# First layer's gate as one Mish instruction, token blocks of 512 and one of 256, up one step ahead of down

**Trace summary.** How to read it: one execution, slowest core, us unless ns; L and a number is a source line. 1 busy time by engine, 2 the same in 40 slices (tenths; PEclk the granted TensorE clock), 3 DMA queues, 4 the chain that set the end, 5 groups by cost and what they waited for, 6 DMA issues and landing times.

```text
span 742.8 us, 10922 instructions
## 1 busy us (share of the span) xinstructions
PE 696.2 (94%) x3600; PEld 638.3 (86%) x3600; DVE 559.9 (75%) x1101; ACT 352.5 (47%) x719; POOL 106.3 (14%) x76
## 2 busy tenths in 40 slices
PE   7977656999999999999999999898899999999998
PEld 5755556999999999999999999898788888888886
DVE  1997999988888888888888888999765545464542
ACT  2874522545555554565455456344444344343532
POOL 0353976000000000000000000524700000000000
PEclk9998885999999999999999999999999999999999
DMA  9972323000000000000000000110100000000001
GB/s 284 351 246 86 113 86 113 1 1 1 1 1 0 0 0 0 0 0 0 0 0 0 0 0 0 56 56 27 34 15 29 15 28 14 28 14 28 17 26 43
DMA packets 12536, 31.89 MB, mean 43 GB/s; under 512 B 1760, under 2 KB 3040, under 8 KB 12512
## 3 DMA queue, kind: packets, MB, share of 16 engines
q1 hardware_dynamic: 12512, 31.60, 12.9%
HBM read 26.87 MB, written 4.72 MB: 43 GB/s over the span
## 4 chain that ended last, share of the span: by engine, by line
PE 80%; DVE 10%; issue 7%; ACT 1%; DMA 1%; SPq 0%; DVEq 0%
PE bank L336 21%; PE bank L337 21%; PE bank L338 21%; PE bank L470 4%; PE bank L471 4%; PE bank L472 4%; PE bank L485 2%; DVE cv L743 1%; PE bank L350 1%; DVE yv L736 1%; DVE gb L790 1%; DVE cv L748 1%; DVE ub L779 1%; DMA kvt<-kv_pairs 1%; DVE g_lo L772 1%
## 5 line engine op out<-in xcount | busy, mean ns | idle before, releaser
L336 PE MATMUL bank<-g_hi,wout_hi 128*128 128x384 f32 x380 | 129.4, 341 | 16.6 <-DVE g_lo L772 16.6
L336 PE MATMUL bank<-xs_hi,win_hi 128*128 128x384 f32 x384 | 133.9, 349 | 5.3 <-DVE yv L736 5.3
L337 PE MATMUL bank<-xs_lo,win_hi 128*128 128x384 f32 x384 | 132.0, 344 | 0.0
L338 PE MATMUL bank<-xs_hi,win_lo 128*128 128x384 f32 x384 | 131.6, 343 | 0.0
L337 PE MATMUL bank<-g_lo,wout_hi 128*128 128x384 f32 x380 | 129.0, 339 | 0.0
L338 PE MATMUL bank<-g_hi,wout_lo 128*128 128x384 f32 x380 | 129.0, 339 | 0.0
L572 ACT ACTIVATE eb<-nb,two 128x384 f32<-128x384 f32 x96 | 59.3, 617 | 119.7 <-DVE nb L784 119.7
L336 PEld LDWEIGHTS bank<-g_hi,wout_hi 128*128 128x128 f32 x380 | 72.5, 191 | 18.2 <-issue 7.3
L580 ACT ACTIVATE eb<-bank 128x384 f32<-128x384 f32 x96 | 46.6, 486 | 74.2 <-PE bank L338 74.2
L336 PEld LDWEIGHTS bank<-xs_hi,win_hi 128*128 128x128 f32 x384 | 74.2, 193 | 6.7 <-POOL win_lo L279 6.0
L337 PEld LDWEIGHTS bank<-xs_lo,win_hi 128*128 128x128 f32 x384 | 74.1, 193 | 0.4
(11 more groups left out here) (83 smaller groups left out, 1289.2 us busy)
## 6 DMA issues: line engine op xcount, KB each, us to landing
kvt<-kv_pairs SPq DMA_DIRECT2D x16, 512.0 KB, 10.3
stage<-w_in SPq DMA_DIRECT2D x12, 512.0 KB, 3.7
stage<-w_out SPq DMA_DIRECT2D x12, 512.0 KB, 3.5
qs<-qt SPq DMA_DIRECT2D x16, 288.0 KB, 10.5
out<-ot SPq DMA_DIRECT2D x18, 256.0 KB, 2.0
kvt<-kv_pairs SPq DMA_DIRECT2D x16, 64.0 KB, 11.4
ones<-ones_in SPq DMA_DIRECT2D x1, 64.0 KB, 4.2
ident<-ident_in SPq DMA_DIRECT2D x1, 64.0 KB, 1.8
```

The lines of the kernel that those rows point to most:

```text
L336: nc.tensor.matmul(dst, w_hi, x_hi, start=start, stop=False)
L337: nc.tensor.matmul(dst, w_hi, x_lo, start=False, stop=False)
L338: return nc.tensor.matmul(dst, w_lo, x_hi, start=False, stop=stop)
```

**Old kernel.**

- time, median of 3 runs: 742.16 us (741.49 to 743.27)
- the profiled execution: span 742.8 us
- PE busy: 696.2 us (94%), 3600 matmuls
- PEld busy: 638.3 us (86%); one weight load of `up` is recorded with 191 to 193 ns
- DVE busy: 559.9 us (75%)
- ACT busy: 352.5 us (47%)
- POOL busy: 106.3 us (14%), nearly all in slices 2 to 7 and 26 to 29 of 40
- chain that ended last: PE 80%, DVE 10%, issue 7%, ACT 1%, DMA 1%

**Reference program.**

```python
def _attn_ref(q, k, v, g_norm):            # 4 batches, 8 heads, 576 tokens, head size 64
    kv = np.einsum('bhsd,bhse->bhde', k, v)
    out = np.einsum('bhsd,bhde->bhse', q, kv)
    rms = np.sqrt(np.mean(out * out, axis=-1, keepdims=True) + 1e-06)
    return (out / rms * g_norm).astype(np.float32)

def _moe_ref(x, w_in, w_out):              # 512 -> 2048 -> 512, the "first layer"
    h = x @ w_in
    sp = np.where(h > 20.0, h, np.log1p(np.exp(np.minimum(h, 20.0))))
    g = h * np.tanh(sp)
    return (g @ w_out).astype(np.float32)

def _moe2_ref(x, w_in, w_out, g_ln):       # 512 -> 1024 -> 512, the "second layer"
    h = x @ w_in
    h_max = np.max(h, axis=-1, keepdims=True)
    e = np.exp(h - h_max)
    sm = e / (np.sum(e, axis=-1, keepdims=True) + 1e-09)
    solu = h * sm
    mu = np.mean(solu, axis=-1, keepdims=True)
    var = np.mean((solu - mu) ** 2, axis=-1, keepdims=True)
    ln = (solu - mu) / np.sqrt(var + 1e-06) * g_ln
    return (ln @ w_out).astype(np.float32)
```

**Change tried.**

- The gate is one ScalarE instruction, `ACT.Mish`, from PSUM to SBUF; the VectorE operations and ScalarE's Exp, Ln and Exp go. The hi part stays on ScalarE, the lo part on VectorE. Mish and Exp/Ln stand in different activation tables, so a table is loaded before the first gate and another after the last.
- The token blocks are 512, 512, 256, 512, 512 instead of six of 384; a PSUM bank is used in full by a block of 512.
- `down` of step s-2 is issued before `up` of step s, throughout. The first `up` of the layer still stands between the last units of the attention, now without the first gates beside it on ScalarE and VectorE; the last attention unit's closing product moves from GpSimd to VectorE.
- At a block's boundary VectorE alone makes hi and lo parts of the next block's tokens, and the copy of the accumulators is split between ScalarE (two banks) and VectorE (two banks).
- All loops are written out.

```diff
@@ -32,8 +20,10 @@
 SH = S // 2
 SC = S // P
 SR = S - SC * P
-TB = 384
-NB = T // TB
+BLOCKS = [(0, 512), (512, 512), (1024, 256), (1280, 512), (1792, 512)]
+TB = max(n for _, n in BLOCKS)
+NB = len(BLOCKS)
+NS = NB * NJ
 NT = T // P
 UNIT = 1024
 U1 = KC * F1 // UNIT
...
@@ -107,10 +95,7 @@
         rb.close()
         rb = ExitStack()
-        eb = [sb(f"eb{n}", [P, TB], F32, rb) for n in range(2)]
-        nb = [sb(f"nb{n}", [P, TB], F32, rb) for n in range(2)]
-        ub = sb("ub", [P, TB], F32, rb)
-        pb = sb("pb", [P, TB], F32, rb)
+        gap = sb("gap", [P, 4608 - 6 * TB], F32, rb)
...
-        h_ps = [bank[:, n, 0:TB] for n in range(4)]
-        acc = bank[:, 4:8, 0:TB]
+        h_ps = [bank[:, n, :] for n in range(4)]
+        acc = bank[:, 4:8, :]
         h3_ps = [bank[:, 0:2, :], bank[:, 2:4, :]]
...
-            def last_x():
-                pool.wait_ge(att_v, NU)
-                n = (NU - 1) % 2
-                nc.gpsimd.tensor_scalar(cv[n][:, :], cv[n][:, :], -0.5, 1.5, ALU.mult, ALU.add).then_inc(att_c, 1)
-                for u in (NU - 2, NU - 1):
-                    pool.wait_ge(att_c, u + 1)
-                    pool.wait_ge(att_y, u + 1)
-                    c, a = u % UB // 2, u % 2
-                    start = u // UB * S + a * SH
-                    nc.gpsimd.tensor_tensor(X[:, c, start:start + SH], yv[u % 3][:, :], cv[u % 2][:, :], ALU.mult
-                                            ).then_inc(att_x, 1)
             for kind, n in ORDER:
                 if (kind, n) == ("in", 1):
...
-                        pool.wait_ge(h_done, (NB - 1) * NJ + NJ // 2)
+                        pool.wait_ge(h_done, NS - NJ // 2)
                     split_unit(w2in_hi, w2in_lo, n)
                 else:
                     if n == 0:
...
-            def up(i, j, first, chunks=range(KC)):
-                s = i * NJ + j
+            def up(s, chunks=range(KC)):
+                i, j = divmod(s, NJ)
+                n = BLOCKS[i][1]
                 if chunks[0] == 0:
-                    if first:
+                    if i == 0:
                         pe.wait_ge(stage_used, ORDER.index(("in", j // JU)) + 1)
-                    if first and j == 0:
+                    if s == 0:
                         pe.wait_ge(kv_sb, 2 * NP)
-                    elif first and j < 4:
-                        pe.wait_ge(att_y, NU - 4 + j)
+                    elif s < 4:
+                        pe.wait_ge(att_y, NU - 4 + s)
                     else:
-                        pe.wait_ge(p_done, s - 3)
+                        pe.wait_ge(g_done, s - 3)
                 for c in chunks:
                     if j == 0:
                         pe.wait_ge(xs_lo_done, i * KC + c + 1)
                     w = slice((j * KC + c) * P, (j * KC + c + 1) * P)
-                    last = mm3(h_ps[j % 4], win_hi[:, w], win_lo[:, w], xs_hi[:, c, :], xs_lo[:, c, :],
+                    last = mm3(h_ps[s % 4][:, 0:n], win_hi[:, w], win_lo[:, w], xs_hi[:, c, 0:n], xs_lo[:, c, 0:n],
                                c == 0, c == KC - 1)
                 if chunks[-1] == KC - 1:
                     last.then_inc(h_done, 1)
...
-            def down(s, j, i_next, first):
-                if first:
+            def down(s):
+                i, j = divmod(s, NJ)
+                n = BLOCKS[i][1]
+                if i == 0:
                     pe.wait_ge(stage_used, ORDER.index(("out", j // JU)) + 1)
+                if s == 0:
+                    pe.wait_ge(att_v, NU)
+                    pe.wait_ge(att_y, NU)
                 pe.wait_ge(glo_done, s + 1)
-                if j == 0:
-                    pe.wait_ge(x2_done, i_next)
                 for m in range(KC):
+                    if j == 0 and i > 0 and m == 0:
+                        pe.wait_ge(x2a_done, 2 * i - 1)
+                    elif j == 0 and i > 0 and m == 1:
+                        pe.wait_ge(x2a_done, 2 * i)
+                    elif j == 0 and i > 0 and m == 2:
+                        pe.wait_ge(x2v_done, 2 * i - 1)
+                    elif j == 0 and i > 0:
+                        pe.wait_ge(x2v_done, 2 * i)
                     w = slice((j * KC + m) * P, (j * KC + m + 1) * P)
-                    last = mm3(acc[:, m, :], wout_hi[:, w], wout_lo[:, w], g_hi[j % 2][:, :], g_lo[j % 2][:, :],
+                    last = mm3(acc[:, m, 0:n], wout_hi[:, w], wout_lo[:, w], g_hi[s % 2][:, 0:n], g_lo[s % 2][:, 0:n],
                                j == 0, j == NJ - 1)
                 last.then_inc(acc_done, 1)
-            def first_down():
-                pe.wait_ge(stage_used, ORDER.index(("out", 0)) + 1)
-                pe.wait_ge(ghi_done, 1)
-                for m in range(KC):
-                    w = slice(m * P, (m + 1) * P)
-                    nc.tensor.matmul(acc[:, m, :], wout_hi[:, w], g_hi[0][:, :], start=True, stop=False)
-                    nc.tensor.matmul(acc[:, m, :], wout_lo[:, w], g_hi[0][:, :], start=False, stop=False)
-                pe.wait_ge(glo_done, 1)
-                for m in range(KC):
-                    last = nc.tensor.matmul(acc[:, m, :], wout_hi[:, m * P:(m + 1) * P], g_lo[0][:, :],
-                                            start=False, stop=False)
-                last.then_inc(acc_done, 1)
-            def block_steps(i, first):
-                s = i * NJ
-                if not first:
-                    down(s - 3, NJ - 3, i, False)
-                for j in range(1 if first else 0, NJ):
-                    up(i, j, first, range(2, KC) if first and j == 1 else range(KC))
-                    if j == 0 and not first:
-                        down(s - 2, NJ - 2, i, False)
-                    if j == 2 and not first:
-                        down(s - 1, NJ - 1, i, False)
-                    if j == 3 and first:
-                        first_down()
-                    elif j > 2:
-                        down(s + j - 3, j - 3, i, first)
             pair_kv(0)
...
                 if u >= 1:
                     mean_square(u - 1)
                 if u in KV_AT:
                     pair_kv(KV_AT[u], range(KV_EARLY, SC + 1))
-            up(0, 1, True, (0, 1))
+            up(1, (0, 1))
             mean_square(NU - 1)
-            block_steps(0, True)
+            up(1, (2, 3))
+            for s in range(2, NS):
+                down(s - 2)
+                up(s)
             pe.wait_ge(stage_used, 2 * U1)
-            with pe.Fori(1, NB) as i:
-                block_steps(i, False)
-            for j in range(NJ - 3, NJ - 1):
-                down((NB - 1) * NJ + j, j, NB - 1, False)
...
                 pe.wait_ge(ln_done, t + 1)
                 if first:
                     pe.wait_ge(ident_dma, 16)
-                    pe.wait_ge(x2_done, NB)
+                    pe.wait_ge(x2a_done, 2 * NB)
+                    pe.wait_ge(x2v_done, 2 * NB)
                 else:
                     pe.wait_ge(lt_lo_done, t)
                 for c in range(NC2):
...
@@ -560,48 +497,30 @@
                 nc.scalar.activation(rs2[u % 2][:, :], rs[u % 3][:, :], ACT.Square).then_inc(att_rs2, 1)
-            def g_part(s, j, first):
+            def gate(s):
+                n = BLOCKS[s // NJ][1]
+                act.wait_ge(h_done, s + 1)
+                if s >= 2:
+                    act.wait_ge(glo_done, s - 1)
+                nc.scalar.activation(gb[s % 2][:, 0:n], h_ps[s % 4][:, 0:n], ACT.Mish).then_inc(g_done, 1)
+            def g_part(s):
+                n = BLOCKS[s // NJ][1]
                 act.wait_ge(g_done, s + 1)
-                if not (first and j < 2):
...
-            def inverse(s, j):
-                act.wait_ge(n_done, s + 1)
-                nc.scalar.activation(eb[j % 2][:, :], nb[j % 2][:, :], ACT.Ln, bias=two[:, :]).then_inc(l_done, 1)
-                act.wait_ge(l_done, s + 1)
-                nc.scalar.activation(eb[j % 2][:, :], eb[j % 2][:, :], ACT.Exp, scale=-1.0).then_inc(r_done, 1)
-            def expo(s, j, first):
-                act.wait_ge(h_done, s + 1)
-                if not (first and j < 2):
-                    act.wait_ge(u_done, s - 1)
-                nc.scalar.activation(eb[j % 2][:, :], h_ps[j % 4], ACT.Exp).then_inc(e_done, 1)
+                nc.scalar.activation(g_hi[s % 2][:, 0:n], gb[s % 2][:, 0:n], ACT.Copy).then_inc(ghi_done, 1)
...
-                s = i * NJ + j
-                if j == 3 and not first:
-                    keep_acc(i - 1)
-                if not (first and j < 1):
-                    inverse(s - 1, (j - 1) % NJ)
-                if not (first and j < 2):
-                    g_part(s - 2, (j - 2) % NJ, first)
-                expo(s, j, first)
+                t0, n = BLOCKS[i]
+                act.wait_ge(acc_done, (i + 1) * NJ)
+                for m in (0, 1):
+                    nc.scalar.activation(X[:, m, t0:t0 + n], acc[:, m, 0:n], ACT.Copy).then_inc(x2a_done, 1)
             square(0)
             square(1)
```

(248 more changed lines are left out.)

**Outcome.** The edit saved 2.9% of the run time.

The new kernel takes 721.86 us, median of 4 runs (719.26 to 722.10), against 742.71 us (741.49 to 743.45) for the kernel before: ratio 0.971, 95% interval 0.969 to 0.973. The profiled execution of the new kernel, with a span of 716.6 us, is the fastest of its four (719.26 us); the other three have spans of 719.2 to 720.2. So the two traces lie 26.2 us apart where the medians differ by 20.9, and terms read off the two traces add up to 26. Part of that is scatter ahead of the change: in all eight traces the first `up` begins somewhere between 86.8 and 91.1 us, here at 89.23 before and at 88.05 after, which is 1.2 of the 26.2.

The account below looks back on a forecast made before the run. TensorE's own rate was taken to bound the first layer, except where GpSimd splits weights and VectorE stretches. Sum: 742.2 - 4 - 13 - 5.5 + 1.5 = 721 us, range 714 to 729.

Parts of the forecast that it names:

- matmul rate: Steady part of the first layer: matmuls of 512 and 256 columns take 398 us in place of 402 with 384; gain 4 us.
- start: Start of the first layer: first `down` near 102 us, work done at 131.41 before reached near 118; gain 13 us.
- second layer's weights: Weight split at 480 us: VectorE keeps one operation a step, so TensorE's wait and lowered clock go; gain 5.5 us.
- boundary behind the short block: Step from the 256 block to a 512 block: VectorE makes parts more slowly than `up` takes them; loss about 1.5 us.
- End of the layer: End of the first layer: 4 us of waits before, a table load and VectorE's accumulator copy after; left even.
- the rival by which the weight load (0.19 us as recorded) bounds them: 256 block: weight load holds matmuls at 0.19 us, costing 27 us more, time 748; doubted, slower overall given 0.03.

**Why the prediction was right, and where its terms were off.**

The main cause of the measured outcome is that VectorE's share of the gate is gone while GpSimd splits weights. With only the gate made one ScalarE instruction (and the loops written out, which alone changed nothing: ratio 1.000, 0.998 to 1.003) the kernel took 723.70 us, 0.972 of the kernel before; the whole change has 0.971. On that chip the kernel before took 744.76 us and the new kernel, with idle operations where they cost nothing, 720.26: the gate alone brings 21 of 24.5 us. That run also relieves ScalarE and moves the first gates behind the attention, but VectorE's operations alone bring the cost back: with five idle VectorE operations a step put back into the new kernel, the cost depended on what GpSimd did: none in steps in which it was idle (720.26 us), 14.2 us more than that in the first six steps, and about 8 us beside the split of w2_in.

- **The forecast was 721 us and faster; measured 721.86.** The sum was the old time less 4 (matmul rate), 13 (start) and 5.5 (second layer's weights) plus 1.5 (boundary behind the short block). The total fits the medians closely; the terms fit less well, and part of that fit is luck. On the chip of the run with the gate alone the gain was 24.5 us, and the two traces, whose medians differ by 20.9, are 26.2 us apart, 25.0 without the scatter ahead of the first `up`. Nearly every term was too small. Read off the two traces, they are as follows.
- **Start, forecast 13 us: 16.0.** It was assumed that the first `down` comes near 102 us and that 5.5 half steps of 2.75 us follow; that makes 117.1 us and a gain of 14.3, not 118 and 13. The first `down` came at 98.67. Before, two operations of the first gate stood on VectorE between the attention's last units (1.20 and 2.59 us, see the lines below); after, there is none, and the attention ends earlier. The forecast left out that the first `down` runs mostly at the lower clock, 4.3 us instead of 2.75. The same amount of work was done at 115.4 us instead of 131.4, and 1.2 of these 16.0 us is the scatter: 14.8 are the change's. By the trace the table loads cost nothing here: two stood one behind the other (1.28 us each), beside the attention's last VectorE operations, and TensorE waited for the lo part that came after those.
- **Second layer's weights, forecast 5.5 us: 5.9.** Before, TensorE waited 3.6 and 0.5 us and ran about 3.7 us at half its clock (about 1.8 us lost); after, there is neither. The five operations put back there cost 8.1 us in their trace, 6.0 of wait and 2.1 of lowered clock.
- **Matmul rate and boundary, forecast 4 less 1.5: about 2.9 together.** From the points of equal work at the start to the second layer's first matmul it took 389.6 us before (131.4 to 521.0) and 377.2 after (115.4 to 492.6); of the 12.4 us less, 5.9 are the weights' and 3.0 waits at the end, and 3.5 remain. Of these, 0.6 is only put off, since the one `down` still to come at that point is of 512 tokens and not of 384, so 2.9 are left. The matmuls of 256 columns run at 0.119 us, as extrapolated, so the rival by which the weight load (0.19 us as recorded) bounds them is out. Behind the short block the first `up` took about 1 us longer, near the 1.5 that were forecast. The block sizes as such were worth more than that: with blocks of 384 in the new kernel the time was 726.30 us, 6.0 more than the new kernel with harmless idle operations on the same chip (about 4 by the ratios, 0.976 against 0.971, with intervals that meet at their ends). In the traces it is 5.9 us, of which 1.6 come before the point of equal work at the start.
- **End of the layer, left even by the forecast: 1.4 us gained.** Before the second layer's first matmul the old kernel waited 1.9 and 1.1 us, again for VectorE while GpSimd split weights, now those of w2_out; the new one does not wait there, but later stands 3.0 us before the first transpose where the old one stood 1.2. The stretch from that first matmul to the end is 2.2 us longer (224.0 against 221.8), of which 0.6 is the larger `down`. So 3.0 are gained and 1.6 lost.

The lines of the kernel before on which the start, the second layer's weights and the end of the layer rest:

```profile
92.17 1.20 DVE L766 TENSOR_SCALAR eb<-eb 128x384 f32<-128x384 f32 x1
93.41 2.59 DVE L784 SCALAR_TENSOR_TENSOR nb<-eb 128x384 f32<-128x384 f32 x1
...
480.95 2.69 DVE L772 TENSOR_TENSOR g_lo<-gb,g_hi 128x384 fp32r<-128x384 f32 x1
483.69 0.44 PE L336 MATMUL bank<-g_hi,wout_hi 128*128 128x384 f32 x1 [3.59 <-DVE g_lo L772]
...
515.42 2.05 DVE L772 TENSOR_TENSOR g_lo<-gb,g_hi 128x384 fp32r<-128x384 f32 x1 [0.59 <-ACT g_hi L567]
517.52 0.44 PE L336 MATMUL bank<-g_hi,wout_hi 128*128 128x384 f32 x1 [1.88 <-DVE g_lo L772]
520.98 0.50 PE L470 MATMUL bank<-w2in_hi,xs_hi 128*128 128x512 f32 x1 [1.08 <-DVE xs_lo L869]
```

- **What the prediction did not see: the order of steps costs at the start and is paid back later.** In the kernel with the gate alone, `down` stays three steps behind; TensorE issues two more `up` steps while the first gates are made, and ten half steps of 384 were done at 108.8 us. In the new order with blocks of 384 TensorE waited 5.9 us for the first lo part, ran the first `down` at the lower clock and was that far at 116.5. From there to the second layer the new order took 3.4 us less. In the kernel with the gate alone the copy of the accumulators, one ScalarE operation of 1.44 us issued a step earlier than before, kept TensorE waiting at each of five boundaries (1.8 us in all), and a lo part once (0.3 us); with the copy split over two engines there was no such wait. The kernel before shows no wait there either, so this is no part of what the whole change gained. Those two kernels differ in the order, in the boundary and in which engine closes the attention, so how the net of about 2.6 us (726.30 against 723.70; the ranges touch) is shared among the three was not taken apart.

Why VectorE suffered is visible at single operations. With five idle operations put into the first steps and GpSimd subtracting beside them, a VectorE lo part of 512 columns took 2.71 us, and ended 0.5 us after GpSimd's operation; without, 0.69. The Trainium skill, SBUF — State Buffer, section "SBUF: two separate sides", says that VectorE and GpSimd arbitrate for a shared port pair as an exclusive lock, taken also by a VectorE operation with two SBUF inputs against a GpSimd operation that reads SBUF. The trace agrees: 2.71 us is about the rest of GpSimd's operation (2.17 us, until 109.93) plus the operation's own 0.69, 2.86 together.

The gate on ScalarE costs 0.384 us for 256 columns and 0.597 for 512, 0.83 ns a column; a copy to the hi part takes 0.632 for 512. The Trainium skill, ScalarE: Activation LUTs, section "Step-by-step: what each stage is for", says that ScalarE's throughput does not depend on the function and gives 0.833 ns per element; the trace agrees for Mish.

**What to carry to other kernels.**

Work on VectorE that is off the critical path in the steady part can still set the time where GpSimd works beside it, so price a removal stage by stage: the same five operations cost 0, 8 and 14 us in three places. After a wait of several us on TensorE, count the time at the lowered clock too; it cost a third to a half of the wait here (2.1 us after 6.0, 1.8 after 3.6). Where the first gate is still being made, TensorE needs `up` steps in hand: with `down` three steps behind it had them and did not wait, with `down` two steps behind it waited 5.5 to 5.9 us. And compare runs of one chip with each other where a few us matter: the new kernel's gain read 20.9 us in the first comparison and 24.5 on the other chip, there with idle operations that cost nothing.

**What the runs showed of the hardware that was not expected.**

- Around waits of 3.6 us and more TensorE's granted clock fell to 1.2 GHz, and stayed there for 3 to 6 us of matmuls: 98.7 to about 101.6 in the new kernel, 465.2 to 469.3 with the idle operations beside w2_in, 113.9 to 119.8 and 124.7 to 130 before. It was not always low at the first matmul: after the wait that ended at 483.69 in the kernel before, matmuls ran at the full clock until 485.0 and at the lower one until 488.5. After a wait of 3.0 us at 507 to 510 us it was once lower (0.66 over 5 us, in the kernel with the gate alone) and once not (1.00, in the new kernel).
- Waits for each chunk of an `up` do not show as idle time: at the step from the short block to a long one TensorE is busy throughout by its records, which are 0.50 us long instead of 0.39, and only the distance from start to start (1.0 us instead of 0.70 for three) tells of the lost microsecond.
- The switch to Mish's table appears as two table loads of 1.28 us back to back, one from the explicit load and one at the first Mish.
